# Routing by a slot-to-token table with gathered rows, the first expert's weights loaded in the attention, unread TensorE products between the stages

**Trace summary.** The page is one execution under the profiler, slowest core; times in us unless marked ns, Lnnn a source line. Parts: engine busy times, 40 slices in busy tenths (PEclk is TensorE's granted clock), DMA queues, the critical chain, the costliest instruction groups (busy, mean ns, idle before and its releaser), DMA issues.

```text
span 1083.5 us, 17451 instructions
## 1 busy us (share of the span) xinstructions
PE 986.3 (91%) x5578; PEld 775.4 (72%) x5579; DVE 455.3 (42%) x1148; ACT 317.6 (29%) x798; POOL 341.8 (32%) x493
## 2 busy tenths in 40 slices
PE   5999999992119999999999996999999999999998
PEld 3666666661017888888888875988888888888887
DVE  5667667664425454444554443531212112212111
ACT  3667776760132231221310003621111111111110
POOL 4866566520464674563730003430001001000000
PEclk9999999995559999999999997999999999999999
DMA  6655555462584564454621336010002002001001
GB/s 157 145 129 130 126 122 133 116 236 76 184 289 122 169 198 137 137 167 126 195 89 46 131 109 212 1 40 19 1 1 78 1 1 78 1 1 39 1 1 39
DMA packets 125009, 107.85 MB, mean 100 GB/s; under 512 B 85694, under 2 KB 85990, under 8 KB 124942
## 3 DMA queue, kind: packets, MB, share of 16 engines
q1 hardware_dynamic: 103598, 63.62, 20.4%
q10 hardware_dynamic: 18432, 33.56, 10.6%
q0 software_dynamic: 2912, 9.81, 2.8%
HBM read 78.19 MB, written 23.52 MB: 94 GB/s over the span
## 4 chain that ended last, share of the span: by engine, by line
PE 68%; POOL 2%; DMA 1%; DVE 1%; issue 1%; ACT 0%; POOLq 0%
PE ps_hm L1225 19%; PE ps_ym L1241 14%; PE ps_h L923 13%; PE ps_y L938 13%; PE ps_z L1241 4%; PE ps_t L959 2%; POOL xs_dram L635 2%; PE ps_z L944 2%; PE ps_x L907 1%; PE ps_ut L1211 1%; DMA xs_dram<-x_rows,slot_tok 0%; PE ps_u L1202 0%; DMA xs<-xs_dram 0%; DMA x<-ys_dram,slot_flat 0%; DVE x L1107 0%
## 5 line engine op out<-in xcount | busy, mean ns | idle before, releaser
L1125 DVE SCALAR_TENSOR_TENSOR hT_lo<-ps_hm,hT_hi 128x512 fp32r<-128x512 f32 (+1 forms) x80 | 51.1, 638 | 254.6 <-ACT hT_hi L1180 254.6
L1180 ACT ACTIVATE hT_hi<-ps_hm 128x512 fp32r<-128x512 f32 (+1 forms) x80 | 44.4, 556 | 299.8 <-PE ps_hm L1225 299.7
L1225 PE MATMUL ps_hm<-uT_hi,wa_hi 128*128 128x512 f32 (+1 forms) x320 | 120.7, 377 | 1.5 <-DVE uT_lo L1099 1.4
L1225 PE MATMUL ps_hm<-uT_hi,wa_lo 128*128 128x512 f32 (+1 forms) x320 | 119.8, 374 | 0.0
L1225 PE MATMUL ps_hm<-uT_lo,wa_hi 128*128 128x512 f32 (+1 forms) x320 | 119.5, 374 | 0.0
L1047 POOL DMA_INDIRECT x<-ys_dram,slot_flat x18 | 17.2, 956 | 294.1 <-DMA out_y<-x 184.7
L923 PE MATMUL ps_h<-xwa_hi,xT_hi 128*128 x200 | 90.6, 453 | 4.3 <-issue 4.3
L736 POOL TENSOR_TENSOR xwa_lo<-xw_raw,xwa_hi 128x512 fp32r<-128x512 f32 x56 | 71.4, 1290 | 57.5 <-ACT xwa_hi L777 57.2
L1241 PE MATMUL ps_ym<-wb_lo,hT_hi 128*128 128x512 f32 x224 | 87.8, 392 | 0.0
L1241 PE MATMUL ps_ym<-wb_hi,hT_hi 128*128 128x512 f32 x224 | 87.5, 391 | 0.0
L1241 PE MATMUL ps_ym<-wb_hi,hT_lo 128*128 128x512 f32 x224 | 87.5, 391 | 0.0
(11 more groups left out here) (195 smaller groups left out, 1884.7 us busy)
## 6 DMA issues: line engine op xcount, KB each, us to landing
xw_raw<-in_w ACTq DMA_DIRECT2D x128, 256.0 KB, 3.1
cum_bc<-cum_dram SPq DMA_DIRECT2D x32, 288.0 KB, 3.8
xs_dram<-zero SPq DMA_DIRECT2D x1, 6900.0 KB, 22.5
xs<-xs_dram SPq DMA_DIRECT2D x25, 276.0 KB, 4.1
ys_dram<-ys SPq DMA_DIRECT2D x25, 256.0 KB, 2.4
x_rows<-x_pair SPq DMA_DIRECT2D x32, 160.0 KB, 2.8
out_y<-x SPq DMA_DIRECT2D x18, 256.0 KB, 2.1
q_raw<-in_q SPq DMA_DIRECT2D x32, 128.0 KB, 2.8
```

The lines of the kernel that those rows point to most:

```text
L1125: nc.vector.scalar_tensor_tensor(hT_lo[g % RING][:, 0:w], ps_h[g % 2][:, 0:w], 0.0, hT_hi[g % RING][:, 0:w], ALU.max, ALU.subtract).then_i ...
L1180: nc.scalar.activation(hT_hi[g % RING][:, 0:w], ps_h[g % 2][:, 0:w], ACT.Relu).then_inc(h_hi_done, 1)
L1225: ins = nc.tensor.matmul(ps_h[g % 2][:, 0:w], wp[:, c, P * m:P * (m + 1)], up[:, c, 0:w], start=(j == 0), stop=(j == len(products) - 1))
```

**Starting point.**

| what | us |
|---|---|
| median of 3 runs | 1085.43 (1083.78 to 1085.87) |
| the profiled execution: its own time, its span | 1085.34, 1083.5 |
| TensorE's last attention product, near | 245 |
| first scatter issued, near | 281 |
| first expert product | 320.81 |
| one expert tile in the steady loop | 13.20 |
| last eviction of an expert tile starts | 655.50 |
| first hidden product of the mixer | 668.64 |
| PE busy, over the span | 986.3 (91%) |
| POOL busy, over the span | 341.8 (32%) |
| POOL, one `xwa_lo` piece (128x512) | 1.29 |

**Computes.**

```python
# attention: B=4, H=8, S=576, D=64
cum = np.cumsum(np.maximum(s, 0.0), axis=-1)
bias = -(cum[:, :, :, None] - cum[:, :, None, :])
scores = np.where(causal, -1e9, scale * q @ k.T + np.minimum(bias, 0.0))
x = softmax(scores) @ v                          # reshaped to (4, 576, 512)

# experts: 8 of them, w1 (8, 512, 1024), w2 (8, 1024, 512)
for b in range(B):
    prev_e = -1
    for s in range(S):
        fresh_e = int(np.argmax(logits[b, s]))
        if s == 0 or local_gate[b, s] < 0.5:     # local_gate: sigmoid(x @ w_local)
            e = fresh_e
        else:
            e = prev_e if prev_e >= 0 else fresh_e
        prev_e = e
        h = np.maximum(x[b, s] @ w1[e], 0.0)
        out[b, s] = p[e] * (h @ w2[e])           # p: softmax of the logits

# mixer: rank 32, hidden 2048
xt = x.transpose(0, 2, 1)
u = x + (xt @ U @ V).transpose(0, 2, 1)
y = u + np.maximum(u @ w_ch1, 0.0) @ w_ch2
```

**Modification.** The attention stores its rows into a DRAM table `x_dram` of 1 + 2304 rows; row 0 is zero, and behind the 512 columns each row holds its batch's copy of `U`'s row in one of four blocks of 32 columns, the others zero. The sort is written anew without the trip through DRAM: transposes and sums on TensorE, comparisons on VectorE, and a product that turns them into `idx`, the token row of each slot. GpSimd then gathers each tile's rows by `idx` straight into one of 21 buffers in SBUF; the scatters, the zeroing of `xs_dram` and the reloads are gone, and `prob` comes from a second product of the sort. The sixteen pieces of expert 0 are loaded one per pair of heads in the attention, rounded on ScalarE and split on GpSimd. GpSimd gathers tiles 0 to 2, splits the sixteen pieces of expert 1, gathers tiles 3 to 20, and goes on with expert 2; there are three piece buffers, not four. Expert `r` is now always the `r`-th of the order, so no expert numbers are read from a table, and the tile loop is unrolled. `keep_running(n)` issues `n` products whose result nobody reads: 8 after the attention, 4, 5, 5 and 20 between the steps of the sort, 8, 6 and 6 ahead of the mixer. The mixer's second tile mixes and turns in PSUM banks of its own. The attention no longer stands behind a block that waits for the table load.

The diff, cut to its core; old lines of the sort are left out but for its trip through DRAM:

```diff
             def store(i):
                 sp.wait_ge(normed, NT * (i + 1))
+                b, c = divmod(i, PPB)
+                rows = x_dram[1 + SEQ * b:1 + SEQ * (b + 1), :]
                 for h in range(2):
-                    at = P * (i % PPB) + HD * h
-                    sp.dma_start(x_rows[:, i // PPB, :, at:at + HD], x_pair[i % 2][:, :, h, 0:HD]).then_inc(x_out[i % 2], 16)
+                    cols = slice(P * c + HD * h, P * c + HD * (h + 1))
+                    sp.dma_start(rows[0:FULL, cols].rearrange("(t p) d -> p t d", p=P), x_pair[i % 2][:, 0:END, h, 0:HD]).then_inc(x_out[i % 2], 16)
+                    sp.dma_start(rows[FULL:SEQ, cols], x_pair[i % 2][0:LAST, END, h, 0:HD]).then_inc(x_out[i % 2], 16)
+
...
+            def copy_u():
+                sp.wait_ge(zero_out, 48)
+                for b in range(BATCH):
+                    cols = slice(DM + RANK * b, DM + RANK * (b + 1))
+                    sp.dma_start(x_dram[1 + SEQ * b:1 + SEQ * (b + 1), cols], U).then_inc(u_in, 16)
+
+            def load_first(p):
+
...
+                if p >= PRE:
+                    sp.wait_ge(pre_lo, p - PRE + 1)
+                sp.dma_start(pre_raw[p % PRE][:, :], piece).then_inc(pre_in[p % PRE], 16)
...
                 if i + 2 < PAIRS:
                     load_qk(i + 2)
                     load_cum(i + 2)
-                if i == 0:
-                    for b in range(BATCH):
-                        sp.dma_start(x_rows[:, b, 0:END, UCOL:UCOL + RANK], U[0:FULL, :].rearrange("(t p) r -> p t r", p=P)).then_inc(u_in, 16)
-                        sp.dma_start(x_rows[0:LAST, b, END, UCOL:UCOL + RANK], U[FULL:SEQ, :]).then_inc(u_in, 16)
                 if 1 <= i and i + 1 < PAIRS:
                     load_v(i + 1)
-                if i == PAIRS - 1:
-                    sp.wait_ge(zeroed, 1)
-                    sp.dma_start(xs_dram.rearrange("(t p) w -> p t w", p=P),
-                                 zero[:, :].unsqueeze(1).to_broadcast([P, MAX_TILES, XW])).then_inc(xs_zeroed, 16)
+                if i == 0:
+                    load_first(0)
+                if i + 1 < PAIRS:
+                    load_first(i + 1)
+                if i == 1:
+                    clear_rows()
+                if i == 2:
+                    sp.dma_start(table[:, :], tables_in).then_inc(table_in, 16)
+                if i == 4:
+                    copy_u()
                 if i:
                     store(i - 1)
             store(PAIRS - 1)
-            sp.wait_ge(u_in, 32 * BATCH)
-            for done in x_out:
-                sp.wait_ge(done, 16 * PAIRS)
+            sp.wait_ge(table_in, 16)
...
+            def split_first(p):
+                pool.wait_ge(pre_hi, p + 1)
+                pool.wait_ge(bias_done, 2 * NT * min(p + 2, PAIRS))
+                hi, lo = first_piece(p)
+                nc.gpsimd.tensor_tensor(lo, pre_raw[p % PRE][:, :], hi, ALU.subtract).then_inc(pre_lo, 1)
+
...
+            def round_first(p):
+                act.wait_ge(pre_in[p % PRE], 16 * (p // PRE + 1))
+                nc.scalar.copy(first_piece(p)[0], pre_raw[p % PRE][:, :]).then_inc(pre_hi, 1)
+
+            act.dma_start(ident, tables_in[:, 0:P]).then_inc(ident_in, 16)
             for g in range(TILES + V_LAG):
+                if g == NT + 1:
+                    round_first(0)
+                if NT < g < TILES and g % NT == 3:
+                    round_first(g // NT)
                 if g >= V_LAG:
...
+            keep_running(8)
...
+    ps_keep, ps_fresh = banks("ps_keep", 2), banks("ps_fresh", 2)
+    ps_e, ps_tok, ps_prob = banks("ps_e", 1), banks("ps_tok", 1), banks("ps_prob", 1)
+
...
+    GROUPS = 4
+    GC = BT // GROUPS
+
+    @block.vector
+    def _(dve):
+        done = [0]
+
+        def step(ins, ready=None):
+
+            done[0] += 1
+            ins.then_inc(v_step, 1)
+            dve.wait_ge(v_step, done[0])
+            if ready is not None:
+                dve.sem_inc(ready, 1)
+
+        L = logits[:, :, :, :].rearrange("p t b g -> p (t b) g")
+        E = L[:, :, 0:EX]
+        z = L[:, :, EX]
+        wide = [P, BT, EX]
+        index = one["expert_index"].unsqueeze(1).to_broadcast(wide)
+        by_expert = [P, EX, BT]
+        nc.vector.memset(e_row[:, SEQ:PAD], -1.0)
+        nc.vector.scalar_tensor_tensor(choice[:, 0, :], z, KEEP_AT, one["not_first"], ALU.is_ge, ALU.mult).then_inc(keep_ready, 1)
+        step(nc.vector.tensor_reduce(top[:, :], E, AX.X, ALU.max))
+        step(nc.vector.tensor_tensor(below[:, :, :], E, top[:, :].unsqueeze(2).to_broadcast(wide), ALU.is_lt))
+        step(nc.vector.scalar_tensor_tensor(below[:, :, :], below[:, :, :], float(EX), index, ALU.mult, ALU.add))
+        step(nc.vector.tensor_reduce(choice[:, 1, :], below[:, :, :], AX.X, ALU.min))
+        dve.wait_ge(keep_ready, 1)
+        step(nc.vector.scalar_tensor_tensor(choice[:, 1, :], choice[:, 0, :], 0.5, choice[:, 1, :], ALU.is_lt, ALU.mult), choice_ready)
+        step(nc.vector.tensor_tensor(prob[:, :, :], E, top[:, :].unsqueeze(2).to_broadcast(wide), ALU.subtract), exp_ready)
+        dve.wait_ge(keep_done, 1)
+        dve.wait_ge(p_step, FRESH_PS)
+        step(nc.vector.tensor_tensor_scan(e_row[:, 0:SEQ], keeps[:, :], ps_fresh[0:BATCH, 0:SEQ], 0.0, ALU.mult, ALU.add), e_ready)
+        dve.wait_ge(exp_done, 1)
+        step(nc.vector.tensor_reduce(total[:, :], prob[:, :, :], AX.X, ALU.add))
+        step(nc.vector.tensor_scalar(total[:, :], total[:, :], 1e-9, None, ALU.add))
+        step(nc.vector.reciprocal(total[:, :], total[:, :]))
+        dve.wait_ge(p_step, E_PS)
+        step(nc.vector.tensor_tensor(owns[:, :, :], ps_e[:, 0:BT].unsqueeze(1).to_broadcast(by_expert),
+                                     one["expert_index"].unsqueeze(2).to_broadcast(by_expert), ALU.is_equal))
+        step(nc.vector.tensor_tensor_scan(count[:, :, :].rearrange("p e c -> p (e c)"), one["goes_on"],
+                                          owns[:, :, :].rearrange("p e c -> p (e c)"), 0.0, ALU.mult, ALU.add), count_ready)
+        dve.wait_ge(p_step, SUMS_PS)
+        before, of_all = ps_e[:, 32:32 + EX], ps_e[:, 32 + EX:32 + 2 * EX]
+        step(nc.vector.tensor_tensor(over[:, :, :], one["tile_ends"].unsqueeze(1).to_broadcast([P, EX, MORE]),
+                                     of_all.unsqueeze(2).to_broadcast([P, EX, MORE]), ALU.is_lt))
+        step(nc.vector.tensor_reduce(more[:, :], over[:, :, :], AX.X, ALU.add))
+        step(nc.vector.tensor_tensor_scan(end[:, :], more[:, :], one["ones"][:, 0:EX], 0.0, ALU.add, ALU.add))
+        step(nc.vector.tensor_tensor(first[:, :], end[:, :], more[:, :], ALU.subtract))
+        step(nc.vector.scalar_tensor_tensor(first[:, :], first[:, :], float(P), before, ALU.mult, ALU.add))
+        step(nc.vector.tensor_tensor(count[:, :, :], count[:, :, :], first[:, :].unsqueeze(2).to_broadcast(by_expert), ALU.add))
+        step(nc.vector.scalar_tensor_tensor(count[:, :, :], count[:, :, :], -float(P), owns[:, :, :], ALU.add, ALU.mult))
+        step(nc.vector.tensor_reduce(slot1[:, :], count[:, :, :].rearrange("p e c -> p c e"), AX.X, ALU.add))
+        step(nc.vector.tensor_scalar(slot[:, :], slot1[:, :], -1.0, None, ALU.add))
+        step(nc.vector.tensor_scalar(row_i[:, :], slot[:, :], P - 1, None, ALU.bitwise_and))
+        step(nc.vector.tensor_copy(row[:, :], row_i[:, :]))
+        step(nc.vector.tensor_tensor(tile_at[:, :], slot1[:, :], row[:, :], ALU.subtract))
+        tiles = [P, BT, TW]
+        step(nc.vector.tensor_tensor(in_tile[:, :, :], one["tile_rows"].unsqueeze(1).to_broadcast(tiles),
+                                     tile_at[:, :].unsqueeze(2).to_broadcast(tiles), ALU.is_equal))
+        nc.vector.tensor_tensor(tok_in[:, :, :], in_tile[:, :, :], one["token"].unsqueeze(2).to_broadcast(tiles), ALU.mult)
+        for n in range(GROUPS):
+            cols = slice(GC * n, GC * (n + 1))
+            each = [P, GC, P]
+            nc.vector.tensor_tensor(in_row[:, cols, :], one["row"].unsqueeze(1).to_broadcast(each),
+                                    row[:, cols].unsqueeze(2).to_broadcast(each), ALU.is_equal).then_inc(tok_ready, 1)
+        step(nc.vector.tensor_tensor(prob[:, :, :], prob[:, :, :], owns[:, :, :].rearrange("p e c -> p c e"), ALU.mult))
+        step(nc.vector.tensor_reduce(p_tok[:, :], prob[:, :, :], AX.X, ALU.add))
+        step(nc.vector.tensor_tensor(p_tok[:, :], p_tok[:, :], total[:, :], ALU.mult))
+        step(nc.vector.tensor_copy(p_hi[:, :], p_tok[:, :]))
+        step(nc.vector.tensor_tensor(p_lo[:, :], p_tok[:, :], p_hi[:, :], ALU.subtract))
+        dve.wait_ge(p_step, TOK_PS)
+        nc.vector.tensor_copy(idx[:, :], ps_tok[:, 0:MAX_TILES]).then_inc(routed["idx"], 1)
+        for part, p in enumerate((p_hi, p_lo)):
+            nc.vector.tensor_tensor(prob_in[:, :, part, :], in_tile[:, :, :], p[:, :].unsqueeze(2).to_broadcast(tiles),
+                                    ALU.mult).then_inc(prob_in_ready, 1)
+        each = [1, MAX_TILES, EX]
```

(233 more changed lines are left out.)

502 lines of the change are left out of this document (175 added, 327 removed).

**After the run.** Run time went down by 4.4%.

The changed kernel takes 1037.26 us (median of 4, 1035.76 to 1038.26), against 1085.25 us before in the same comparison: a ratio of 0.9559, interval 0.9542 to 0.9575, or 48 us less. The forecast was 1040 us, in a range of 1030 to 1050.

A forecast was written before the change was run, and what follows sets the result against it. The prediction saw the change act between attention and first expert product, where nothing overlaps on TensorE, with TensorE full in the tile loop. Its terms -31 - 9 - 1.5 - 3.5 - 2 + 2 = -45 gave 1040 us, range 1030 to 1050.

The forecast's parts named there:

- The main cause: Between attention and first expert product: twenty scatters, their landing and the reload give way to one gather, net -31 us.
- The 5.2 us: Ahead of the first expert product: one gather, about 1.2 us of issue and 4 us of landing.
- 9 us less: In the sort: no trip through DRAM, perhaps ten fewer small VectorE steps, but wide comparison tiles; 8 to 11 us shorter.
- near 281: Start of the first expert product (`ps_h`), which was at 320.81 us, after the savings on scatters and sort.
- From then on nothing in the tile loop changes: After the first 24 expert products: 13.2 us a tile as before, with TensorE full.
- 1.5 us for the first expert products: First 24 expert products, 7.21 us before: some 1.5 us less, the clock kept up by the unread products.
- The mixer's -3.5 us: Ahead of the mixer: own banks for the second turn save about 2 us, the clock about 1.5 us.
- a balance of zero: In the attention: -2 us for the start, +2 us for splits and loads.
- -2 for a start without the table barrier: At the attention's start: no table barrier any more, 2 us less.
- +2 for the splits: In the attention: sixteen pieces split on GpSimd (1.3 us each) and 4 MB more loads, partly hidden, 2 us more.
- The feared slower case: GpSimd's splits and eighteen gathers delay experts at weight changes and bind the attention: 1095 us; 0 to 3 us expected; slower 0.02.

**Why the prediction came out right in the total, and where its steps missed.**

**The main cause held, and in its size.** The forecast took 31 us from the stretch between the first indirect DMA and the first expert product: twenty scatters one after another on GpSimd, their landing and the reload, replaced by one gather. The traces give 39.0 us before and 8.0 after, 31.0 less, out of 47.6 in all, and this is the main cause of the gain. That it is the issue in a row on GpSimd that cost the time, a run shows: with eighteen of the gathers moved ahead of the first tile's, the first product came 25.8 us later and the kernel took 1063.4 us, 26.1 more than the changed one's 1037.3. The eighteen issues are 22.9 us of it, at 1.25 us each; a wait for the sort's second result, which the moved order brings with it, is 3.3. In the changed kernel the same gathers run behind the first tiles' products, at the same 1.25 us whether the DMA engines are busy for 0.57 or for 0.93 of the time, and cost nothing that shows. The 5.2 us that the forecast left for the gather's issue and landing are spent, but by another: the sort's second product (4.47 us) ends at 266.64 us, when the gather issued at 261.21 has landed.

**What the sort gives back was sized too small, and its start left out.** The forecast gave the sort 9 us less, for a trip through DRAM and some ten small VectorE steps. From its first step to the first indirect DMA it is 13.5 us less (29.8 to 16.3). The forecast read TensorE as having no product in that stretch, but it has 22 from 270 to 283 us, and in the kernel before VectorE waited 8.8 us for such products and 2.2 us for the trip; the longest of these waits:

```profile
273.85 0.17 DVE L554 CAST slot_tok<-ps_r 128x16 int32<-128x16 f32 x1 [5.07 <-PE ps_r L625]
```

In the changed kernel these waits are 1.4 us together, which is 9.6 of the 13.5 us. This is read from the traces; no run changes the sort alone. Without any unread product `idx` came 1.8 us later, so the clock has a part in it. On top, the sort starts 3.9 us sooner after the last logits (5.91 to 1.96 us). That gap was in the trace before, with a zeroing DMA of 6.9 MB in flight at 373 GB/s, and the sum had no term for it. With that DMA moved to an earlier place in the kernel before, the gap was 3.0 us, so most of the excess was its doing; it then held up the attention's stores instead (1088.1 us, 3 to 4 us slower). The changed kernel clears 1.2 MB in its place. Together with the 3.2 us of the attention (below) this is why the first expert product starts at 269.2 us and not near 281, as forecast.

**"From then on nothing in the tile loop changes" was wrong.** A tile takes 13.44 us, before 13.20, which is 5.5 us over 23 tiles. The code of a tile has the same products; but all weights now lie in one tensor that begins 96 bytes beyond a multiple of 128, where the four tensors before began at multiples. With that tensor moved by 96 bytes, and with it only two that the tile loop does not read, a tile took 13.20 us again and the kernel 1031.3 us, 6.0 less than the changed one. A diff that rearranges allocations changes addresses, and the forecast looked at operations only.

**The unread products were expected to save 3 us and save nothing that shows.** The forecast had 1.5 us for the first expert products and about as much for the mixer's. They do hold the granted clock at 1.00, the 2.4 GHz level, up to 260 us; but TensorE, whose narrow products wait for VectorE, is busy 3.98 of the five us before that and 0.14 of the two behind it, the clock falls to 0.50, which is 1.2 GHz, and the first 24 expert products take 8.23 us instead of 7.21; at 280 us it falls again, to 0.66 over five microseconds, and the next 24 take 7.42 instead of 5.73. Those two make 2.7 of the 3.0 us by which the first tiles got slower. Ahead of the mixer 2.56 us of them stand on the path. Without any of them the first 48 took 7.20 and 5.86 us and the kernel 1038.7 us (ratio 0.9554 to 0.9594 to the kernel before; with them 0.9542 to 0.9575). The full clock was back at about the same time, as a clock of 0.60 against 0.56 from 270 to 275 us shows, while the first product started 1.8 us later, so fewer products ran at the low one. By the Trainium skill, "TensorE: Matmul & The Clock Gate", section "What's actually happening", the clock follows how busy the array has lately been; the trace agrees for the first fall, which came when TensorE had all but stopped. Why the second came is open: TensorE had waited 3.25 us between two tiles, but with the weights moved by 96 bytes it waited as long and the clock did not fall.

**The mixer's -3.5 us was near its gain of 4.7, mostly for another reason.** The forecast rested on PSUM banks of its own for the second turn (-2) and on the clock (-1.5). Without the unread products the first hidden product starts 11.71 us after the last eviction, 1.4 us sooner than before (13.14), which is as much of the banks' gain as can have reached it, though no run takes the banks back; with the unread products it starts after 13.43 us. They repay it in the first sixteen steps, 46.1 us against 48.1 without them and 47.2 before. The other 3.9 us are the last 64 steps, 363.7 us instead of 367.6: the mixer's tensors now begin at multiples of 128 bytes, before 64 bytes beyond one. Moved back by 64 bytes, these steps took 367.7 us and the kernel 1040.6 us.

**The attention was sized as a balance of zero and gained 3.2 us.** The forecast had -2 for a start without the table barrier and +2 for the splits. The first product starts at 6.83 us instead of 9.42, so the start is 2.6 of the 3.2; this is read from the traces alone. The sixteen pieces split on GpSimd cost less than their +2: without them the last logits come at 242.37 us, in the five kernels with them at 242.8 to 243.7. What they are worth appears when they are left out: 1054.4 us, 17.2 more. The forecast said only that the first expert needs no load then. In that run the splits of expert 0 ran beside the sort, which took 7.6 us longer, and held GpSimd until the gather of tile 3 was late, so that this tile came 15.8 us later. The Trainium skill, "SBUF — State Buffer", section "Who interferes with whom", says that a VectorE instruction with two SBUF inputs contends with a GpSimd instruction that reads SBUF, and that the later one is blocked until the other ends; the trace agrees: a VectorE scan over 8 columns, with both inputs in SBUF, took 1227 ns beside the splits and 0.18 us without them, and ended at 252.97 us, where the split beside it ended at 252.93. A conversion with a single input took 1.08 us instead of 0.18 beside the next splits, so two inputs are not the whole of it here.

Errors of both signs met in the total: -4.5 (sort), -3.9 (its start), -3.2 (attention), +4.5 (first tiles), +5.75 (tile loop), -1.2 (mixer), so that 1040 us stood 3 us from 1037.3. That it stood so near is luck: gains of 12.8 us that the sum did not have met losses of 10.3 that it did not have either. The feared slower case, waits at each change of expert, did not come: from the third tile to the last two the chain is TensorE alone. Its price was also mis-added: a loss of 45 us on top of the forecast gives 1085 us, and 1095 us would take 55.

**What to carry to other kernels.**

When rows must be reordered before a stage may start, let the consumer gather them tile by tile: only the first tile's indirect DMA is then on the path, while a scatter of everything puts each issue (1.25 us here) in front. On the engine that issues them, count the other work in line: weight pieces ahead of a gather delay a tile as surely as the gather's own cost. After a change of allocations compare the time of one product in each stage, and look at the operands' start addresses if it has moved. Before moving a large transfer, look at what is queued behind it: here two stores waited, and the attention with them.

**What the runs showed of the hardware.**

- The cadence of TensorE's 512-column products depends on where the operand that streams through it (the moving one) begins in SBUF. The 24 second products of a tile take 5.60 us (233 ns each) with the weights 96 bytes beyond a multiple of 128, and 5.48 us (228 ns) at a multiple. In the mixer a step of 24 near the end takes 5.49 us (229 ns) 64 bytes beyond a multiple and 5.44 us (227 ns) at one. A multiple of 128 is not always the faster place: twelve hidden products of 256 columns take 1.41 us beyond one and 1.44 at one. In the mixer all tensors that it allocates moved together, so which of them matters is open, as is why aligned weights in the expert loop stay at 228 ns.
- The Trainium skill, "TensorE: Matmul & The Clock Gate", section "Wait — 56ns, not 53.3ns?", gives 215.7 ns from start to start for 512 columns at 2.4 GHz. An estimate from that page is 5.18 us for 24 products; the best step here takes 5.44 us at a granted clock of 1.00, and the measurement decides.
- A small VectorE operation can take as long as the GpSimd operation beside it: 1227 ns for 8 columns, against 0.18 us alone.
- One DMA of 6.9 MB, issued in the middle of a buffered stage, stops TensorE by way of the stores behind it: for 22.5 us at 373 GB/s it filled the DMA engines, the issue of two stores took 15.55 us instead of 1.30, VectorE waited 6.7 us for the buffer and TensorE 5.2 us for VectorE. The clock then was 0.50 for five microseconds, and the last logits came 7.7 us later.
